# Clearing an attention weight buffer on ScalarE in three pieces instead of by one GpSimd memset

## The chip, the cores and the metric

The kernel runs on one core of a Trainium2 chip. The metric is the device time of one execution in microseconds (us), taken as the median of several runs. The core has five instruction streams that run side by side and wait for one another by semaphores: TensorE (matmuls, "PE" in the profile, its weight loads "PEld"), VectorE ("DVE"), ScalarE ("ACT"), GpSimd ("POOL") and SyncE ("SP"), which issues the DMA transfers.

## The reference

Three layers in a row over 4 sequences of 768 tokens. Only the first one bears on the change.

```python
f = 1.0 / (1.0 + np.exp(-f_logit))
for t in range(S):
    state = f[:, :, t, :, None] * state + np.einsum('bhd,bhe->bhde', k[:, :, t], v[:, :, t])
    y[:, :, t] = np.einsum('bhd,bhde->bhe', q[:, :, t], state)
...
xn = (x - mu) / np.sqrt(var + 1e-06) * g_ln
ch = np.maximum(xn @ w_ch1, 0.0) @ w_ch2
x + ch
...
h = np.maximum(x @ w_in, 0.0)
conv_out += conv_w[k] * hp[:, k:k + S, :]
h * sigmoid(conv_out) @ w_out
```

The first is a gated linear attention with 8 heads of 48 channels. The second is a normalisation with a two-layer network of 384, 1536 and 384 channels and a residual, the third a network with a convolution over three tokens and a gate.

## The kernel before, in words

The 3072 tokens are cut into eight units of 384 tokens, and each unit into three chunks of 128. A unit goes through a *tree* (the attention weights within each chunk, built in six levels of scores, from pairs of tokens up to halves of 64), through *ends* (the attention output `y`, the running state, the normalisation and the transposes that make the next layer's input) and through the *MLP* (`up` and `down`, with the products split into a high and a low half, so three matmuls each). In steady state the MLP of one unit, the ends of the next and the tree of the one after run interleaved.

The order of the work is written out by hand. `START` (L359) is the list for the beginning: a word such as `xn2.0` is the step `xn` with argument 2 of unit 0, and `.a` is the first chunk of unit 0, which goes ahead. `walk` (L401) hands each engine the steps that it has a function for, in the list's order; engines keep that order strictly and wait for one another only by semaphores. `PERIOD` (L324) is the list for the units behind.

`AT[0]` and `AT[1]` (128 x 3 x 8 x 128 numbers each) hold the attention weights of the even and the odd units. Scores are written into parts of them, by VectorE for the first three levels (`mask`, L801) and by ScalarE for the rest (`copy`, L648), and what no level writes has to be zero. The first three units use a buffer that has to be cleared: `AT[0]` for unit 0 by a VectorE memset at the very start (L729), `AT[1]` for unit 1 by a GpSimd memset in its opening (L579), and `AT[0]` once more for unit 2 by a GpSimd memset, step `azero0.2` (L581), when unit 0's three chunks of `y` are finished (`y_done`). From unit 3 on every unit writes the same places as two units before.

The steps that stand near `azero0.2`: on GpSimd `pow2.0` ahead of it (L616, the reciprocal root of the variance of unit 0's last chunk, flag `rstd_ready`), and `near1.1` behind it (L586, three multiplies at L590, L592 and L594 over the tile NEAR of unit 1; the second waits for ScalarE's sigmoid, L643). On VectorE `xn` (L903, XN, waits for `rstd_ready`), `pK` (L783, the K products), `xl` (L914, XL), `pT` and `pQ` (L789 and L794). TensorE's `xnt` (L1101) transposes XN, ScalarE's `xh` (L682) copies the transposes to XH, VectorE's `xl` makes XL, and `up0.0` (L1131) needs XL. Other ScalarE steps there are `xadd` (L669, copies `y` to X), `wlo` (L710, low halves of the weights), `gates` (L635, sigmoids of F) and `ktok` (L676).

Of the kernel before, what the change touches and what calls it, by code (L numbers as in the profile page):

```python
# [27 lines left out]
P = 128  # L28
B, H, S, D = 4, 8, 768, 48
# [141 lines left out]
def phase_a(nc, sbuf, sem, bank, pair, q, k, f, v, near, g_ln, w1, w2, x2d, w3, cw, w4):  # L171
    with ExitStack() as own:
# [69 lines left out]
        const_step = sem("const_step")  # L242
        const_ready = sem("const_ready")
        gap_zero = sem("gap_zero")
        f_ahead, q_ahead, k_ahead = sem("f_ahead"), sem("q_ahead"), sem("k_ahead")
        f_ready = sem("f_ready")
        odd_ready = sem("odd_ready")
# [107 lines left out]
        def placed(text):  # L355
# [12 lines left out]
            copy4.a score5.0 pT4.0 pK5.a warm10.0 pQ4.0 wlo6.0 copy4.0 pow0.0 warm11.0 y0.0 copy5.a ktr0.0  # L368
            wsub9.0 baseQ0.1 kv0.0 pK5.0 pT5.a pT5.0 score0.1 warm12.0 warm13.0 wlo7.0 ktr1.0 pQ5.a pQ5.0
            pK6.a wsub10.0 copy5.0 ktr2.0 pT6.a kv1.0 y1.0 xadd0.0 pQ6.a pK6.0 pow1.0 warm14.0 pT6.0 pow2.0  # L370
            ktok0.0 wsub11.0 wsub12.0 pT0.1 pQ6.0 pQ0.1 azero0.2 score1.1 y2.0 nsum0.1 norm0.0 xnt0.0 kv2.0
            wsub13.0 wsub14.0 mask0.1 whi5.0 st0.0 mask1.1 wlo8.0 pK1.1 ktok1.0 xn0.0 pT1.1 xnt1.0 wsub15.0
            score2.1 xacc0.0 sscale1.0 wlo9.0 pQ1.1 xnt2.0 whi6.0 xacc1.0 st1.0 norm1.0 wlo10.0 sscale2.0
            up0.0 mask2.1 pK2.1 mask3.1 xl0.0 up1.0 pT2.1 xadd1.0 xacc2.0 xn1.0 score3.1 wlo11.0 near1.1
            pQ2.1 gates0.2 norm2.0 down0.0 up2.0 xl1.0 score4.1 st2.0 xn2.0 pK3.1 xl2.0 down1.0 wlo12.0
            whi7.0 mask4.1 pT3.1 up3.0 score5.1 ktok2.0 xh0.0 mask5.1 gates1.2 pQ3.1 xadd2.0 hlo0.0 baseK0.2
            pK4.1 wlo13.0 wlo14.0 pT4.1 pow0.1 pQ4.1 hlo1.0 xh1.0 baseQ0.2 pK5.1 wlo15.0 xh2.0 hhi0.0 pT5.1
            hhi1.0 pQ5.1 hlo2.0 wlv8.0 hlo3.0 down2.0 up4.0 whi8.0 pK6.1 copy3.1 whi9.0 hhi2.0 copy4.1
            down3.0 up5.0 wlv9.0 ktr0.1 y0.1 up6.0 pT6.1 hhi3.0 wlv10.0 pQ6.1 pT0.2 kv0.1 copy5.1 whi10.0
            wlv11.0 hlo4.0 pQ0.2 sscale0.1 hhi4.0 score0.2 xadd0.1 down4.0 norm0.1 up7.0 nsum1.1 neary1.1  # L380
# [20 lines left out]
        def walk(eng, parts):  # L401

            def run(order, mlp, ends, tree):
                for name, arg in order:
                    if name in parts:
                        parts[name](mlp if name in MLP else ends if name in ENDS else tree, arg)

            for (name, arg), where in START:
                if name in parts:
                    part = part_of(where)  # L410
                    parts[name](part if name in TREE else part.u, arg)
            for i in range(1, NU - 2):
                run(PERIOD, Unit(0, i), Unit(0, i + 1), Part(Unit(0, i + 2), WHOLE))
            run(only(MLP + ENDS), Unit(0, NU - 2), Unit(0, NU - 1), None)
            run(LAST, Unit(0, NU - 1), None, None)
# [125 lines left out]
        def gpsimd(pool):  # L541
            count = 0

            def then(ins):

                nonlocal count
                count += 1
                ins.then_inc(const_step, 1)
                pool.wait_ge(const_step, count)

            nc.gpsimd.memset(ID[:], 0.0)
            nc.gpsimd.memset(SELF, 1.0)
            then(nc.gpsimd.memset(MASK[:], 1.0))
            then(nc.gpsimd.affine_select(out=ID[:], in_=ID[:], compare_op=ALU.not_equal, fill=1.0, base=0,
                                         pattern=[[-1, P]], channel_multiplier=1))
            pool.sem_inc(id_ready, 1)
            then(nc.gpsimd.affine_select(out=SELF, in_=SELF, compare_op=ALU.is_ge, fill=0.0, base=0,
                                         pattern=[[-2, HALF], [0, 2]], channel_multiplier=1))
            then(nc.gpsimd.affine_select(out=SELF, in_=SELF, compare_op=ALU.is_ge, fill=0.0, base=0,
                                         pattern=[[2, HALF], [1, 2]], channel_multiplier=-1))  # L560
            pool.sem_inc(const_ready, 1)
            for st in range(MASKED):
                m = 2 << st
                ap = MASK[:, st, :].rearrange("p (n m) -> p n m", m=m)

                then(nc.gpsimd.affine_select(out=ap, in_=ap, compare_op=ALU.is_ge, fill=0.0, base=0,
                                             pattern=[[-2 * m, HALF // m], [0, m]], channel_multiplier=1))

                then(nc.gpsimd.affine_select(out=ap, in_=ap, compare_op=ALU.is_ge, fill=0.0, base=m - 1,
                                             pattern=[[2 * m, HALF // m], [0, m]], channel_multiplier=-1))  # L570

            then(nc.gpsimd.memset(YN[:, 0, 0:HALF], 0.0))
            then(nc.gpsimd.affine_select(out=YN[:, 0, 0:HALF], in_=YN[:, 0, 0:HALF], compare_op=ALU.not_equal, fill=1.0,
                                         base=-1, pattern=[[-2, HALF]], channel_multiplier=1))
            nc.gpsimd.memset(MHALF[:], -0.5)
            nc.gpsimd.memset(GAP[:], 0.0).then_inc(gap_zero, 1)
            nc.gpsimd.memset(ST[0][:], 0.0).then_inc(st_scaled, 1)
            nc.gpsimd.memset(ST[1][:], 0.0).then_inc(const_ready, 1)
            nc.gpsimd.memset(AT[1][:], 0.0).then_inc(const_ready, 1)  # L579

            def azero(*_):  # L581

                pool.wait_ge(y_done, NC)
                nc.gpsimd.memset(AT[0][:], 0.0).then_inc(const_ready, 1)

            def near_(u, c):  # L586
                tt = nc.gpsimd.tensor_tensor
                N = NEAR
                pool.wait_ge(near_in, 16 * nears(u, c + 1))
                tt(N[:, NK], N[:, NQ], N[:, NK], ALU.mult)  # L590
                pool.wait_ge(near_gate, nears(u, c + 1))
                tt(N[:, NF], N[:, NQ], N[:, NF], ALU.mult).then_inc(near_qf, 1)  # L592
                pool.wait_ge(near_qf, nears(u, c + 1))
                tt(N[:, NKO], N[:, NF], N[:, NKO], ALU.mult).then_inc(near_prod, 1)  # L594

            def neary(u, c):
                tt = nc.gpsimd.tensor_tensor
                N = NEAR

                def by_head(ap):  # L600
                    return ap.rearrange("p (h e) -> p h e", h=H)

                if c == 0:
                    pool.wait_ge(v_in[u.par], u.nth(16, 16))
                pool.wait_ge(near_score, nears(u, c + 1))
                tt(by_head(N[:, NQ]), by_head(V[u.par][:, c]), A[:, 0].unsqueeze(2).broadcast_to([P, H, D]), ALU.mult)
                tt(by_head(N[:, NVO]), by_head(N[:, NVO]), A[:, 1].unsqueeze(2).broadcast_to([P, H, D]),
                   ALU.mult).then_inc(near_v, 1)
                pool.wait_ge(near_v, nears(u, c + 1))
                if u.index > 1:  # L610
                    pool.wait_ge(x_ready, u.count(NC, c + 1 - NC))
                elif c == 1:
                    pool.wait_ge(wd_ready, NW - NPE)
                tt(YN[:, c], N[:, NQ], N[:, NVO], ALU.add).then_inc(near_done, 1)

            def pow_(u, c):  # L616
                pool.wait_ge(ve_ready, u.count(NC, c + 1))
                nc.gpsimd.tensor_tensor(RSTD[:, c:c + 1], VE[:, c:c + 1], MHALF[:, c:c + 1],
                                        ALU.pow).then_inc(rstd_ready, 1)

            walk(pool, {"near": near_, "neary": neary, "pow": pow_, "azero": azero})


        def scalar(act):
            act.sem_inc(x2_ready, KT)

            def diag(*_):

                act.wait_ge(id_ready, 1)
                act.wait_ge(g_in, 16)  # L630
                for kt in range(KT):
                    nc.scalar.activation(GD[:, kt], ID[:], ACT.Copy, scale=GLN[:, kt:kt + 1])
                nc.scalar.activation(MINUS, ID[:], ACT.Copy, scale=-1.0).then_inc(gd_ready, 1)

            def gates(p, i):  # L635
                if p.ahead:
# [81 lines left out]
            def xb(*_):  # L718
                act.wait_ge(nxt.xb_in[0], 16)
                for d in range(KT):  # L720
                    nc.scalar.copy(nxt.XBH[0][:, d], nxt.XB[0][:, d]).then_inc(nxt.xbh_ready, 1)

            walk(act, dict(wb=wb, xb=xb, gates=gates, near=near_, copy=copy, xadd=xadd, ktok=ktok, xh=xh, hhi=hhi,
                           xout=xout, diag=diag, whi=whi, wlo=wlo))


        def vector(dve):
# [73 lines left out]
            def mask(p, i):  # L801
                st, g = divmod(i, 2)
                u = p.u
                if g == 0:
                    if st == 0 and u.index in (0, 1, 2):
                        dve.wait_ge(const_ready, u.index + 2)
                    elif st == 0:
                        dve.wait_ge(y_done, u.count(NC, -NC))
                    dve.wait_ge(score_done[p.ahead], u.count(LEVELS, st + 1))
                    if st or u.first:  # L810
                        spare = st + (MASKED + NC) * p.ahead
                        nc.vector.memset(SPARE[:, spare:spare + 1], 0.0)
# [587 lines left out]
```

## Time and profile before

| | us |
|---|---|
| median of 3 runs | 724.51 (724.44 to 724.72) |
| span of the profiled execution, first to last instruction | 725.9 |
| TensorE busy in the span | 706.9 (97%) |
| VectorE busy | 532.4 (73%) |
| ScalarE busy | 313.6 (43%) |
| GpSimd busy | 158.0 (22%) |

The profile comes from one execution. The page has no other time for it than its span, which is 1.4 us above the median of the runs. A row of a timeline gives the start, the duration, the engine, the line, the operation, the tile written and the tile read; idle time of the engine ahead of the row, and what ended it, stand in brackets. The chain of waits follows the work that ended last back through whatever released it.

### The profile page before, as it was taken

Reading aid. Unit: us, or ns where it says so; the run is one execution under the profiler, and the core shown is the slowest. Engines: PE = TensorE matmul, PEld = TensorE weight load, DVE = VectorE, ACT = ScalarE, POOL = GpSimd, SP = SyncE. Lnnn points to the kernel's source line nnn. Section 1 sums busy time; section 2 is a strip of 40 time slices with the busy share of each in tenths; the row PEclk is TensorE's granted clock in tenths of the full one; section 3 lists DMA queues with packets and bytes.
Section 4 is the critical chain, followed back from the end, with each engine's and each line's share of the span. In section 5 each row is a group of like instructions: output and inputs, shape, how many; then the busy total and the mean of one; then the engine's idle time right before and its main releaser. Section 6 shows DMA issues by size and latency. Waiting matters only on the chain.

```text
span 725.9 us, 21086 instructions
## 1 busy us (share of the span) xinstructions
PE 706.9 (97%) x9230; PEld 659.2 (91%) x9230; DVE 532.4 (73%) x990; ACT 313.6 (43%) x604; POOL 158.0 (22%) x174
## 2 busy tenths in 40 slices
PE   5999899999999999999999999999999999999998
PEld 4678799899999999999999999999989999999997
DVE  5879889778868868868867965425387777777764
ACT  3346331431341251251162142124477676776764
POOL 5102313243234323333325315300000000000000
PEclk9999899999999999999999999999999999999999
DMA  8424402332242143232342112135011120220111
GB/s 329 141 89 149 160 3 100 144 122 99 100 165 101 57 166 118 81 121 94 115 156 89 56 59 88 56 114 169 34 38 35 41 76 1 76 75 1 37 39 38
DMA packets 23228, 67.67 MB, mean 93 GB/s; under 512 B 3808, under 2 KB 14816, under 8 KB 23136
## 3 DMA queue, kind: packets, MB, share of 16 engines
q1 hardware_dynamic: 23136, 66.32, 26.4%
q8 instruction: 73, 1.20, 0.7%
q14 instruction: 19, 0.16, 0.1%
HBM read 56.86 MB, written 9.45 MB: 91 GB/s over the span
## 4 chain that ended last, share of the span: by engine, by line
PE 89%; DVE 7%; issue 2%; ACT 1%; DMA 1%; SPq 0%; DVEq 0%; ACTq 0%
PE bank L1127 15%; PE bank L1129 13%; PE bank L1128 13%; PE bank L1322 9%; PE bank L1324 9%; PE bank L1323 9%; PE bank L1020 8%; PE bank L1066 3%; PE bank L956 2%; PE bank L1060 2%; PE bank L1097 1%; PE bank L1036 1%; PE bank L1121 1%; DVE Q L798 1%; PE bank L1111 1%
## 5 line engine op out<-in xcount | busy, mean ns | idle before, releaser
L692 ACT ACTIVATE HHI<-bank 128x384 fp32r<-128x384 f32 x96 | 47.3, 493 | 203.1 <-PE bank L1129 202.9
L1299 DVE SCALAR_TENSOR_TENSOR TB<-HB,CW,TB 128x440 f32<-128x440 f32 x112 | 75.9, 677 | 50.2 <-ACT TB L1262 48.2
L1127 PE MATMUL bank<-XH,W1H 128*128 128x384 f32 x288 | 100.6, 349 | 2.2 <-DVE XL L918 1.6
L1127 PE MATMUL bank<-HHI,W2H 128*128 128x384 f32 x288 | 100.1, 348 | 0.0
L1129 PE MATMUL bank<-XH,W1L 128*128 128x384 f32 x288 | 97.4, 338 | 0.0
L1128 PE MATMUL bank<-XL,W1H 128*128 128x384 f32 x288 | 97.2, 338 | 0.0
L1129 PE MATMUL bank<-HHI,W2L 128*128 128x384 f32 x288 | 96.5, 335 | 0.7 <-issue 0.7
L1128 PE MATMUL bank<-HLO,W2H 128*128 128x384 f32 x288 | 96.4, 335 | 0.0
L922 DVE SCALAR_TENSOR_TENSOR HLO<-bank,HHI 128x384 fp32r<-128x384 f32 x96 | 52.4, 554 | 50.3 <-ACT HHI L692 49.5
L1020 PEld LDWEIGHTS bank<-Q,K 48*64 48x64 f32 x3840 | 65.9, 145 | 14.0 <-issue 13.9
L1020 PE MATMUL bank<-Q,K 48*64 48x32 f32 x3840 | 70.8, 229 | 1.9 <-issue 1.2
L787 DVE TENSOR_TENSOR K<-K,TOT 128x768 f32<-128x768 f32 (+2 forms) x54 | 50.1, 928 | 21.7 <-PE bank L1020 20.9
L1322 PE MATMUL bank<-GHI,W4H 128*128 128x440 f32 x168 | 61.0, 363 | 0.6 <-DVE GLO L1312 0.6
L1322 PE MATMUL bank<-XBH,W3H 128*128 128x442 f32 x168 | 61.2, 364 | 0.3 <-ACT HB L1260 0.3
L1324 PE MATMUL bank<-XBH,W3L 128*128 128x442 f32 x168 | 61.0, 363 | 0.0
L1323 PE MATMUL bank<-XBL,W3H 128*128 128x442 f32 x168 | 60.9, 363 | 0.0
L1324 PE MATMUL bank<-GHI,W4L 128*128 128x440 f32 x168 | 60.7, 361 | 0.0
L1323 PE MATMUL bank<-GLO,W4H 128*128 128x440 f32 x168 | 60.6, 361 | 0.0
L1127 PEld LDWEIGHTS bank<-XH,W1H 128*128 128x128 f32 x288 | 54.8, 190 | 4.2 <-DVE XL L918 2.2
L1127 PEld LDWEIGHTS bank<-HHI,W2H 128*128 128x128 f32 x288 | 54.0, 188 | 1.6
L1128 PEld LDWEIGHTS bank<-XL,W1H 128*128 128x128 f32 x288 | 54.8, 190 | 0.0
L1129 PEld LDWEIGHTS bank<-XH,W1L 128*128 128x128 f32 x288 | 54.8, 190 | 0.0
(129 smaller groups left out, 1388.1 us busy)
## 6 DMA issues: line engine op xcount, KB each, us to landing
NEAR<-near SPq DMA_DIRECT2D x21, 960.0 KB, 4.7
K<-k SPq DMA_DIRECT2D x7, 768.0 KB, 4.9
F<-f SPq DMA_DIRECT2D x7, 768.0 KB, 6.2
Q<-q SPq DMA_DIRECT2D x7, 768.0 KB, 4.8
V<-v SPq DMA_DIRECT2D x8, 576.0 KB, 6.2
x2d<-X SPq DMA_DIRECT2D x8, 576.0 KB, 4.4
XB<-x2d SPq DMA_DIRECT2D x6, 663.0 KB, 6.0
out<-OB SPq DMA_DIRECT2D x6, 660.0 KB, 4.7
```

The costliest lines, as they stand in the source:

```text
L692: nc.scalar.activation(HHI[:, g % RA], ub[g % 2][:, 0:T], ACT.Relu).then_inc(hh_ready, 1)
L787: tt(blocks(Kc, 1 << st, 0), blocks(Kc, 1 << st, 0), spread(p, st, 1), ALU.mult)
L922: nc.vector.scalar_tensor_tensor(out=HLO[:, g % RA], in0=ub[g % 2][:, 0:T], scalar=0.0, in1=HHI[:, g % RA].bitcast(F32), op0=ALU.max, op1= ...
L1020: ins = mm(scores[half, par, at:at + QUARTER], K[u.par][rows, c, j, half], right[:, :, 1, :], start=True, stop=True)
L1066: ins = mm(pair[0][half, par, D * j:D * j + D], AT[u.par][:, c, h, half], V[u.par][:, c, D * h:D * h + D], start=new and j == 0, stop=True ...
L1127: mm(dst, ah, bh, start=start, stop=False, **kw)
L1128: mm(dst, ah, bl, start=False, stop=False, **kw)
L1129: return mm(dst, al, bh, start=False, stop=stop, **kw)
L1299: nc.vector.scalar_tensor_tensor(out=TB[:, g % RB], in0=HB[:, g % RB, tap:tap + TB_], scalar=CW[:, g, tap:tap + 1], in1=TB[:, g % RB], op0 ...
L1322: mm(dst, ah, bh, start=start, stop=False, **kw)
L1323: mm(dst, ah, bl, start=False, stop=False, **kw)
L1324: return mm(dst, al, bh, start=False, stop=stop, **kw)
```

## The change

The GpSimd step is taken out. A ScalarE step of the same name clears the buffer in three pieces, one chunk each, as a copy of one zero element of the tile GAP, spread over 1024 columns. Each piece waits for its own chunk of unit 0's `y` to be finished, the first also for GAP to have been cleared. The three steps stand at three places of `START`. VectorE's first mask of unit 2 waits for the three pieces, by a semaphore of their own. The new lines move all that follows by some lines.

```diff
-            ktok0.0 wsub11.0 wsub12.0 pT0.1 pQ6.0 pQ0.1 azero0.2 score1.1 y2.0 nsum0.1 norm0.0 xnt0.0 kv2.0
-            wsub13.0 wsub14.0 mask0.1 whi5.0 st0.0 mask1.1 wlo8.0 pK1.1 ktok1.0 xn0.0 pT1.1 xnt1.0 wsub15.0
+            ktok0.0 wsub11.0 wsub12.0 pT0.1 pQ6.0 pQ0.1 score1.1 y2.0 nsum0.1 norm0.0 xnt0.0 kv2.0
+            wsub13.0 wsub14.0 mask0.1 whi5.0 st0.0 mask1.1 wlo8.0 azero0.2 pK1.1 ktok1.0 xn0.0 pT1.1 xnt1.0 wsub15.0
...
-            up0.0 mask2.1 pK2.1 mask3.1 xl0.0 up1.0 pT2.1 xadd1.0 xacc2.0 xn1.0 score3.1 wlo11.0 near1.1
+            up0.0 mask2.1 pK2.1 mask3.1 xl0.0 up1.0 pT2.1 xadd1.0 azero1.2 xacc2.0 xn1.0 score3.1 wlo11.0 near1.1
...
-            pK4.1 wlo13.0 wlo14.0 pT4.1 pow0.1 pQ4.1 hlo1.0 xh1.0 baseQ0.2 pK5.1 wlo15.0 xh2.0 hhi0.0 pT5.1
+            pK4.1 wlo13.0 wlo14.0 pT4.1 pow0.1 pQ4.1 hlo1.0 xh1.0 baseQ0.2 pK5.1 wlo15.0 azero2.2 xh2.0 hhi0.0 pT5.1
...
-            def azero(*_):
-
-                pool.wait_ge(y_done, NC)
-                nc.gpsimd.memset(AT[0][:], 0.0).then_inc(const_ready, 1)
...
-            walk(pool, {"near": near_, "neary": neary, "pow": pow_, "azero": azero})
+            walk(pool, {"near": near_, "neary": neary, "pow": pow_})
...
+            def azero(_, c):
+
+                act.wait_ge(y_done, c + 1)
+                if c == 0:
+                    act.wait_ge(gap_zero, 1)
+                nc.scalar.copy(AT[0][:, c].rearrange("p h t -> p (h t)"),
+                               GAP[:, 0, 0:1].broadcast_to([P, H * C])).then_inc(at_clear, 1)
...
-                    if st == 0 and u.index in (0, 1, 2):
+                    if st == 0 and u.index in (0, 1):
                         dve.wait_ge(const_ready, u.index + 2)
+                    elif st == 0 and u.index == 2:
+                        dve.wait_ge(at_clear, NC)
```

GpSimd's order before, from `neary0.1` of unit 1 on; RSTD is written by `pow`, NEAR by `near1.1`:

```order
L614 TENSOR_TENSOR YN<-NEAR 128x384 [waits near_v]
L618 TENSOR_TENSOR RSTD<-VE,MHALF 128x1 [waits ve_ready] x3
L584 MEMSET AT 128x3072 [waits y_done]
L590 TENSOR_TENSOR NEAR<-NEAR 128x384 [waits near_in]
L592 TENSOR_TENSOR NEAR<-NEAR 128x384 [waits near_gate]
L594 TENSOR_TENSOR NEAR<-NEAR 128x384 [waits near_qf]
```

and in the changed kernel, at the same place:

```order
L610 TENSOR_TENSOR YN<-NEAR 128x384 [waits near_v]
L614 TENSOR_TENSOR RSTD<-VE,MHALF 128x1 [waits ve_ready] x3
L586 TENSOR_TENSOR NEAR<-NEAR 128x384 [waits near_in]
L588 TENSOR_TENSOR NEAR<-NEAR 128x384 [waits near_gate]
L590 TENSOR_TENSOR NEAR<-NEAR 128x384 [waits near_qf]
```

The memset is gone, and the three multiplies of `near1.1` follow `pow2.0` directly.

ScalarE's order before, from `gates1.1` to the first two HHI of unit 0; XH is written by `xh`, W2L by `wlo`, X by `xadd`:

```order
L641 ACTIVATE F<-F 128x1024 [waits f_in]
L674 COPY X<-bank 128x384 [waits y_done]
L712 CAST W2L<-bank 128x384 [waits wp_done] x2
L687 CAST XH<-bank 128x3x128 [waits xnt_done]
L712 CAST W2L<-bank 128x384 [waits wp_done]
L687 CAST XH<-bank 128x3x128 [waits xnt_done]
L692 ACTIVATE HHI<-bank 128x384 [waits down_done,up_done] x2
```

and in the changed kernel:

```order
L645 ACTIVATE F<-F 128x1024 [waits f_in]
L678 COPY X<-bank 128x384 [waits y_done]
L716 CAST W2L<-bank 128x384 [waits wp_done] x2
L691 CAST XH<-bank 128x3x128 [waits xnt_done]
L716 CAST W2L<-bank 128x384 [waits wp_done]
L636 COPY AT<-GAP 128x1024 [waits y_done]
L691 CAST XH<-bank 128x3x128 [waits xnt_done]
L696 ACTIVATE HHI<-bank 128x384 [waits down_done,up_done] x2
```

The third piece has come in between the last W2L and the last XH of unit 0. The first piece stands ahead of the second KTOK copy, the second one right behind the X copy of the second chunk.

## Rows read from the trace of the kernel before

**Rows 1.** The page, busy time by engine, share of the span, instructions.

```profile
PE 706.9 (97%) x9230; PEld 659.2 (91%) x9230; DVE 532.4 (73%) x990; ACT 313.6 (43%) x604; POOL 158.0 (22%) x174
```

**Rows 2.** Chain of waits, 74 to 90 us: start, duration, what.

```profile
74.39 2.33 DVE XN L911
76.72 1.67 DVE K L787
...
78.39 0.57 DVE XL L918
...
79.69 0.32 PE bank L1128
...
84.67 0.33 PE bank L1121 x3
84.99 1.53 PE bank L1020 x96
86.53 0.37 PE bank L1127
...
89.85 0.17 PE bank L1020
```

**Rows 3.** Order of time on TensorE around the first up-projection.

```profile
76.77 0.59 PE L1111 MATMUL bank<-ID,XN 128*128 128x128 f32 x3 [1.81 <-DVE XN L911]
...
79.01 0.69 PE L1127 MATMUL bank<-XH,W1H 128*128 128x384 f32 x1 [1.00 <-DVE XL L918]
```

**Rows 4.** Order of time on GpSimd around the memset.

```profile
73.84 2.66 POOL L584 MEMSET AT<- 128x3072 f32 x1
76.46 1.10 POOL L590 TENSOR_TENSOR NEAR<-NEAR 128x384 f32<-128x384 f32 x1
77.53 1.71 POOL L592 TENSOR_TENSOR NEAR<-NEAR 128x384 f32<-128x384 f32 x1
```

**Rows 5.** All instances of XN's line: duration in ns, min/median/max.

```profile
L911 DVE TENSOR_SCALAR XN<-X,MV,RSTD x24: 473/480/2326, 62.2 to 473.6; 128x384 f32<-128x384 f32 x24
```

**Rows 6.** Order of time on GpSimd in steady state.

```profile
194.16 1.00 POOL L590 TENSOR_TENSOR NEAR<-NEAR 128x384 f32<-128x384 f32 x1
```

**Rows 7.** Order of time on VectorE at the same place.

```profile
194.29 1.09 DVE L911 TENSOR_SCALAR XN<-X,MV,RSTD 128x384 f32<-128x384 f32 x1
```

**Rows 8.** By stretch: length, busy time by engine, clock, DMA share, GB/s.

```profile
76.77:77.43 0.66, 0.66 (x5) 0.66 (x6) 0.66 (x1) 0.03 (x1) 0.66 (x1) 0.78 0.99 391
79.01:83.96 4.95, 4.95 (x15) 4.95 (x16) 4.58 (x8) 0.49 (x1) 1.23 (x2) 0.50 0.20 83
...
141.00:145.00 4.00, 2.64 (x58) 2.08 (x57) 2.85 (x4) 2.97 (x8) 0.73 (x1) 1.00 0.02 7
```

**Rows 9.** Order of time on ScalarE around the three new places.

```profile
59.83 0.59 ACT L680 COPY KTOK<-bank 128x512 f32<-128x512 f32 x1 [2.39 <-PE bank L1036]
...
64.62 0.48 ACT L712 CAST W1L<-bank 128x384 fp32r<-128x384 f32 x1 [0.87 <-PE bank L957]
65.39 0.52 ACT L646 ACTIVATE NEAR<-NEAR 128x384 f32<-128x384 f32 x1 [0.29 <-DMA NEAR<-near]
...
69.42 0.48 ACT L687 CAST XH<-bank 128x384 fp32r<-128x384 f32 x1 [1.40 <-PE bank L1111]
...
72.99 0.48 ACT L712 CAST W2L<-bank 128x384 fp32r<-128x384 f32 x1 [0.34 <-PE bank L957]
...
77.40 0.48 ACT L687 CAST XH<-bank 128x384 fp32r<-128x384 f32 x1 [3.93 <-PE bank L1111]
```

**Rows 10.** Groups by form on ScalarE, 0 to 160 us: busy us, mean ns, idle before.

```profile
L641 ACT ACTIVATE F<-F 128x1024 f32<-128x1024 f32 x4 | 4.2, 1055 | 1.1 <-DMA F<-f 1.1
```

**Rows 11.** Order of time on VectorE behind the stretch.

```profile
81.53 0.96 DVE L798 TENSOR_TENSOR Q<-Q,TOT 128x768 f32<-128x768 f32 x1
...
108.12 1.01 DVE L826 TENSOR_TENSOR AT<-bank,MASK 64x384 f32<-64x384 f32 x2 [0.71 <-PE bank L1020]
```

More of the change, by code:

```diff
@@ L244, in phase_a @@
         gap_zero = sem("gap_zero")
+        at_clear = sem("at_clear")
         f_ahead, q_ahead, k_ahead = sem("f_ahead"), sem("q_ahead"), sem("k_ahead")
@@ L721, in xb @@
                     nc.scalar.copy(nxt.XBH[0][:, d], nxt.XB[0][:, d]).then_inc(nxt.xbh_ready, 1)
-            walk(act, dict(wb=wb, xb=xb, gates=gates, near=near_, copy=copy, xadd=xadd, ktok=ktok, xh=xh, hhi=hhi,
+            walk(act, dict(azero=azero, wb=wb, xb=xb, gates=gates, near=near_, copy=copy, xadd=xadd, ktok=ktok, xh=xh, hhi=hhi,
                            xout=xout, diag=diag, whi=whi, wlo=wlo))
```

## The prediction

> **What bounds the kernel now.** Times are read on the profiled execution, whose span of 725.9 us lies 1.4 us above the median of the three runs, 724.51 us; I work out differences inside the span and take them from the median. A measurement of this kernel can tell about 0.2% from no change, which is 1.45 us.
>
> I looked first at the page's busy line [rows 1]. TensorE is busy for 97% of the span, so a change away from TensorE pays only where TensorE waits. The second view is the chain of waits around the removed memset [rows 2]. It leaves TensorE and runs through VectorE: the normalisation XN of unit 0's last chunk takes 2.33 us, then a K product of unit 1 takes 1.67 us, then XL, and only then the first up-projection matmul begins, at 79.01. The third view is TensorE's own order of time [rows 3]: it idles 1.81 us until 76.77, waiting for XN, and another 1.00 us until 79.01, waiting for XL.
>
> Why is XN so slow? The median of its 24 instances is 480 ns and the maximum, this one, 2326 [rows 5]. GpSimd's order of time [rows 4] has the memset of AT[0] from 73.84 to 76.50; XN starts at 74.39, inside it, and ends at 76.72, 0.22 us after the memset. In steady state the same thing shows smaller: a GpSimd multiply lasts from 194.16 to 195.16 [rows 6], and the XN that starts inside it takes 1.09 us and ends at 195.38 [rows 7], again 0.22 us after. So XN cannot run beside a GpSimd instruction that started first; it waits for that one and then runs.
>
> The last view is the granted clock by stretch [rows 8]. It falls inside 76.77 to 77.43 (0.78 is a mixture of 1.00 and 0.50), right after the idle 1.81 us, and is 0.50 from 79.01 to 83.96; later stretches, such as 141 to 145, have 1.00. So these matmuls run on the lower of the two levels, 1.2 GHz, and take 0.32 us each on the chain, where the 18 from 86.53 to 89.85 take 3.32 us, 0.18 each [rows 2].
>
> **The change part by part.** *Removed from GpSimd:* the memset, 2.66 us. The three multiplies of near1.1 are next in that queue and move into its place. Their input and the sigmoid that they need were there long before (that sigmoid ran at 65.39 [rows 9]), so the first starts at 73.84, where the memset did. It takes 1.00 us when nothing holds it up [rows 6], so it ends at 74.84, and XN at 74.84 + 0.22 = 75.06 in place of 76.72. That is **1.66 us** earlier. The bounds: XN not blocked at all would end at 74.39 + 0.48 = 74.87, a gain of 1.85; blocked by all three multiplies it would lose 0.34 (a rival, below). I take 1.66, since rows 6 and 7 are this very pair of instructions.
>
> *The K product behind XN* took 1.67 us on the chain beside the first multiply, which began at 76.46 and ended at 77.56; in XN's place GpSimd's next one then waited for K in turn and took 1.71 [rows 4]. The engines took turns. Now K meets the second multiply in the same way, so I leave its 1.67. Bounds: a free K takes 0.96, as the Q product of equal size does [rows 11], and then XL is held by ScalarE's XH, which gives another 0.5 us at most; nothing is lost if it stays.
>
> By the Trainium skill ("SBUF — State Buffer", Who interferes with whom), GpSimd and VectorE share one pair of ports as an exclusive lock, and a VectorE instruction with two inputs from SBUF is held up only by GpSimd instructions that read SBUF, not by those that only write. This speaks against the change, because a memset that only writes gives way to multiplies that read. By it the K product, which the memset could not have held up, meets a reader now; but the trace has it meeting one already, the first multiply, so the sum is 1.66 us by the row, and by the rule 1.66 too if turns are taken and a loss of 0.34 if they are not.
>
> *TensorE behind it.* XN's transposes start about 75.1, XL ends 1.66 us earlier and the up-projection starts at 79.01 − 1.66 = 77.35. TensorE's idle time from 74.96 (76.77 − 1.81) on becomes 0.15 us ahead of the transposes. Between its two waits TensorE worked for 79.01 − 1.00 − 76.77 = 1.24 us, partly at the low clock; so 1.0 us is left idle behind them, or 1.3 if that work takes 0.9 at the full clock. Together 1.2 to 1.5, where it was 1.81 + 1.00 = 2.81.
>
> *The clock.* From 79.01 to score level 3 of unit 1 at 84.99 [rows 2] are 5.98 us, for 18 matmuls and three transposes. The next 18 take 3.32 at the full clock, the transposes 0.33 [rows 2]. If the clock no longer falls, 5.98 − 3.65 = **2.33 us** go as well. Will it stay? The nearest rows on both sides: the fall came behind one idle piece of 1.81 us [rows 3, 8]; from 141 to 145 TensorE was busy for 2.64 us, so it idled for 1.36, and the clock stayed at 1.00 [rows 8]. The new idle time, 0.15 and then 1.0 to 1.3, is nearest to the row that held. I take the clock as staying; ends of this term: 0 to 2.33.
>
> *What is late next.* Score level 3 needs the Q product that ended at 81.53 + 0.96 = 82.49 [rows 11]; 1.66 earlier that is 80.83, while TensorE gets there at 77.35 + 3.65 = 81.00. So the product is in time by 0.2 us, and the whole gain is 1.66 + 2.33, about **4.0 us**. From there on TensorE is nearly always busy, and loads are released by progress, so I let the gain stand to the end.
>
> *Added to ScalarE:* three copies of 128x1024. No row shows a copy from one broadcast element. A 128x1024 sigmoid takes 1055 ns [rows 10], which I take, being the same engine and size; a third of the memset, 0.89 us, bounds it below, two 128x512 copies of 0.59 us, 1.18, above [rows 4, 9]. Their waits cost nothing, because ScalarE has passed the same counts of finished chunks in the X copies ahead of each. The first lies in 2.39 us of idle time ahead of the copy at 59.83 [rows 9]. The second goes into 0.87 us ahead of 64.62 and pushes that copy by 0.2, which the 0.29 ahead of 65.39 absorbs [rows 9]. The third runs from 73.47 to about 74.5, and XH behind it, at 77.40 before [rows 9], is now wanted at 75.74: cover 1.2 us. So this part costs 0. *VectorE's changed wait:* unit 2's first mask runs at 108.12 [rows 11], more than 30 us after the third copy: 0.
>
> **Rivals.** *The clock falls all the same.* For it: no row shows the clock holding through a single idle piece of 1.0 to 1.3 us while it is still at 1.00. Then the gain is 1.66 if the slow stretch moves along with the work; if it stays where it is, 1.66 us more of work falls into it at half speed, and 0.83 is left. Time 722.8 to 723.7, about 723.2. By the Trainium skill ("TensorE: Matmul & The Clock Gate", Part 1) the monitor's beat runs free of the kernel's start, so runs could differ in it; the three times of before, within 0.28 us, show no such spread.
>
> *The multiplies only take the memset's place.* If GpSimd starts its three without a turn for VectorE, they end at 73.84 + 3.00 and XN at 77.06, 0.34 later than before; K is then 0.71 shorter at best, TensorE idles longer and the clock falls. Time 724.51 − 0.37 to 724.51 + 0.34, so 724.1 to 724.9: no change. Against it: K got its turn between two multiplies [rows 4].
>
> *Slower: the third copy holds up XH.* ScalarE works in order, and XH stands right behind that copy; XL, the up-projection and the clock hang on XH. It decides from 75.74 − 73.47 = 2.27 us a copy, over twice the row. The second copy has 0.87 + 0.29 + 1.40 = 2.56 us of idle time up to the XH at 69.42 [rows 9]. At 4.5 us a copy they are late by 2.2 and 1.9 us, 4.1 together, against 1.66 won: 2.5 slower with the clock down, about 727. Only a broadcast source that is read several times slower than a plain one would do this.
>
> **How the numbers follow.** The forecast (port freed, clock stays) gets 0.60 and lies from 719.9 to 721.2, at 724.51 − 4.0 = 720.5. The clock that falls gets 0.25, about half of it below 723.06, the bound of 0.2%. No turns gets 0.10, slow copies 0.05. Faster is 0.60 + 0.12 = 0.72, the same 0.13 + 0.10 = 0.23, slower 0.05. The range goes from 719.8, for the K product set free, to 724.0, for a clock that falls and the edge of no turns.
>
> **What would show it.** XN at about 0.7 us in place of 2.33 and a K product near 1.7; the near1.1 multiplies starting at 73.8; three ScalarE copies of about 1.06 us, none followed by a late XH; the up-projection starting near 77.4 with 0.18 us between matmuls and a clock of 1.00. A start at 77.4 with 0.32 us between matmuls means the first rival, XN near 2.7 us the second, a copy over 2.3 us the third. If all steps show and the time stands near 724, the gain was given back later at a wait that I took as relative.

## The result, and the profile after

The changed kernel takes 720.49 us, the median of 22 runs (717.53 to 725.85); the kernel before, run in turn with it on the same chip, takes 724.82 us (22 runs, 721.49 to 728.73). The ratio is 0.9942, with a 95% interval from 0.9922 to 0.9963: it is faster by 4.2 us, by anything from 2.7 to 5.7. The forecast was 720.5. Ratios here and below are of fast runs, without one run of 1066.74 and one of 1126.57 us, at granted clocks of 0.62 and 0.56, in two of the experiments.

The profiled execution of the changed kernel took 722.64 us in all, of which its span is 720.9. Its busy line answers to [rows 1]:

```profile
PE 701.8 (97%) x9230; PEld 654.6 (91%) x9230; DVE 531.4 (74%) x990; ACT 316.3 (44%) x607; POOL 153.6 (21%) x173
```

GpSimd is 4.4 us less busy, ScalarE 2.7 more, TensorE 5.1 less for the same 9230 matmuls: more of them ran at the higher clock.

GpSimd's order of time, for [rows 4] (start, duration, engine, line, operation, tile written and read, in brackets the idle time ahead):

```profile
70.51 0.55 POOL L614 TENSOR_TENSOR RSTD<-VE,MHALF 128x1 f32<-128x1 f32 x1 [6.13 <-DVE VE L907]
71.03 1.00 POOL L586 TENSOR_TENSOR NEAR<-NEAR 128x384 f32<-128x384 f32 x1
71.98 1.11 POOL L588 TENSOR_TENSOR NEAR<-NEAR 128x384 f32<-128x384 f32 x1
73.17 1.59 POOL L590 TENSOR_TENSOR NEAR<-NEAR 128x384 f32<-128x384 f32 x1
```

VectorE's, at the same place and at the Q product of [rows 11]:

```profile
71.55 0.69 DVE L917 TENSOR_SCALAR XN<-X,MV,RSTD 128x384 f32<-128x384 f32 x1
72.16 1.75 DVE L791 TENSOR_TENSOR K<-K,TOT 128x768 f32<-128x768 f32 x1
73.92 0.56 DVE L924 TENSOR_TENSOR XL<-bank,XH 128x384 fp32r<-128x384 f32 x1
...
76.67 0.96 DVE L802 TENSOR_TENSOR Q<-Q,TOT 128x768 f32<-128x768 f32 x1
```

XN takes 0.69 us where it took 2.33 [rows 2]. It ends at 72.24, 0.21 us behind GpSimd's first multiply, as it ended 0.22 behind the memset. The K product keeps its length, beside the second multiply now.

TensorE's, for [rows 3]:

```profile
72.30 0.55 PE L1117 MATMUL bank<-ID,XN 128*128 128x128 f32 x3 [0.18 <-DVE XN L917]
...
74.53 0.45 PE L1133 MATMUL bank<-XH,W1H 128*128 128x384 f32 x1 [1.36 <-DVE XL L924]
74.81 0.34 PE L1134 MATMUL bank<-XL,W1H 128*128 128x384 f32 x1
...
78.21 1.60 PE L1026 MATMUL bank<-Q,K 48*64 48x32 f32 x96
```

and the clock by stretch, for [rows 8] (stretch and length; busy time of PE, PEld, DVE, ACT, POOL; granted clock; DMA share; GB/s):

```profile
72.30:74.53 2.23, 0.87 (x6) 0.63 (x7) 2.22 (x4) 0.48 (x1) 2.15 (x2) 1.00 1.02 381
74.53:78.21 3.68, 3.68 (x22) 3.48 (x22) 3.60 (x8) 0.72 (x2) 0.23 (x1) 1.00 0.66 268
```

The idle time ahead of XN's transposes went from 1.81 to 0.18, the one ahead of the first up-projection from 1.00 to 1.36, and the clock stays at 1.00, its upper level. The up-projection reaches score level 3, which starts at 78.21, in 3.68 us; before it took 5.92 by the same starts (5.98 on the chain [rows 2]), at half speed (a granted clock of 0.50, 1.2 GHz) up to 83.96 [rows 8].

ScalarE's, for [rows 9]: the three new copies, the KTOK copy behind the first, the sigmoid that follows a weight copy behind the second, the XH behind the third.

```profile
54.59 1.05 ACT L636 COPY AT<-GAP 128x1024 f32<-128x1024 f32 x1
57.12 0.59 ACT L684 COPY KTOK<-bank 128x512 f32<-128x512 f32 x1 [1.47 <-PE bank L1042]
...
60.93 1.05 ACT L636 COPY AT<-GAP 128x1024 f32<-128x1024 f32 x1
...
62.59 0.52 ACT L650 ACTIVATE NEAR<-NEAR 128x384 f32<-128x384 f32 x1 [0.20 <-DMA NEAR<-near]
...
70.52 1.05 ACT L636 COPY AT<-GAP 128x1024 f32<-128x1024 f32 x1
72.88 0.48 ACT L691 CAST XH<-bank 128x384 fp32r<-128x384 f32 x1 [1.31 <-PE bank L1117]
```

None of them makes these late: all three still wait for something else, 1.47, 0.20 and 1.31 us.

**Where the time went, in the pair of traces.** The changed part can be cut out by two events: the start of `pow2.0` (the last RSTD of unit 0, on GpSimd) and the start of score level 3 of unit 1 on TensorE. I call this *the stretch*. Before, it runs from 73.35 to 84.99, 11.64 us; after, from 70.51 to 78.28 on the chain of waits, 7.77 us. That is 3.87 us less. But the spans differ by 5.0. `pow2.0` itself starts 2.84 us sooner (of the change only two ScalarE copies run ahead of it, and they could only make it later), and behind score level 3 the changed kernel takes 1.7 us longer. Whether these two belong to the change is a question for more traces.

### The profile page after: what moved, and what is told of

Its sections match the earlier page's. It is cut to its first block, busy times and chain, and to the rows that moved or that the text cites. A ratio compares the mean times of both kernels' runs of the same rounds, so it can differ in the third digit from the quotient of the medians.

```text
span 720.9 us, 21089 instructions
## 1 busy us (share of the span) xinstructions
PE 701.8 (97%) x9230; PEld 654.6 (91%) x9230; DVE 531.4 (74%) x990; ACT 316.3 (44%) x607; POOL 153.6 (21%) x173
## 4 chain that ended last, share of the span: by engine, by line
PE 85%; DVE 10%; issue 3%; ACT 1%; DMA 1%; SPq 0%; DVEq 0%; ACTq 0%
PE bank L1133 14%; PE bank L1135 12%; PE bank L1134 12%; PE bank L1328 9%; PE bank L1330 9%; PE bank L1329 9%; PE bank L1026 7%; PE bank L1072 3%; DVE Q L802 2%; PE bank L962 2%; PE bank L1066 2%; DVE ST L886 1%; PE bank L1103 1%; PE bank L1127 1%; PE bank L1042 1%
## 5 line engine op out<-in xcount | busy, mean ns | idle before, releaser
L1026 PEld LDWEIGHTS bank<-Q,K 48*64 48x64 f32 x3840 | 64.2, 142 | 14.6 <-issue 14.5
L1026 PE MATMUL bank<-Q,K 48*64 48x32 f32 x3840 | 69.1, 226 | 2.8 <-DVE Q L802 1.3
L1134 PEld LDWEIGHTS bank<-HLO,W2H 128*128 128x128 f32 x288 | 54.1, 188 | 0.0
```

The lines of the kernel that those rows point to most:

```text
L1026: ins = mm(scores[half, par, at:at + QUARTER], K[u.par][rows, c, j, half], right[:, :, 1, :], start=True, stop=True)
L1134: mm(dst, ah, bl, start=False, stop=False, **kw)
```

## The experiments

Two theories stand against each other. *Port and clock*: XN waits for whatever GpSimd instruction started before it; the shorter one frees 1.66 us, and because TensorE then idles in smaller pieces its clock stays up, for some 2.2 us more. *Port alone*: the clock's fall has its own times, and its absence in the trace of after was luck. *Port* is only a word for what the rows show, that some VectorE instructions wait until one of GpSimd's has ended. The ratios are to runs of the kernel before on the same chip: 33 of them for the first four experiments (median 724.18 us), 29 for the next four (724.54), 23 for the last two (723.83). For each trace I read the stretch, its first part (`pow2.0` to the first up-projection matmul), its second part (from there to score level 3), TensorE's two idle pieces, and the time from score level 3 to the end.

| kernel (of this trace) | `pow2.0` at | XN | K | first part | second part | stretch | idle pieces | half speed in it | score level 3 to end |
|---|---|---|---|---|---|---|---|---|---|
| before | 73.35 | 2.33 | 1.74 | 5.66 | 5.92 | 11.58 | 1.81, 1.00 | 6.83 us | 640.9 |
| before, again | 69.26 | 2.33 | 1.75 | 5.66 | 5.74 | 11.40 | 1.82, 0.70 | 6.83 us | 642.3 |
| after | 70.51 | 0.69 | 1.75 | 4.02 | 3.68 | 7.70 | 0.18, 1.36 | none | 642.7 |
| after, again | 67.70 | 0.69 | 1.75 | 4.03 | 5.18 | 9.21 | 0.18, 1.37 | 3.41 us | 641.4 |
| after, third time | 67.66 | 0.69 | 1.75 | 4.03 | 3.66 | 7.68 | 0.18, 1.36 | none | 643.4 |
| no clearing | 69.76 | 0.69 | 1.75 | 4.03 | 5.22 | 9.25 | 0.18, 1.37 | 3.41 us | 642.2 |
| memset late | 69.07 | 0.69 | 1.75 | 4.03 | 3.68 | 7.71 | 0.17, 1.37 | none | 641.1 |
| multiplies wait | 67.96 | 0.48 | 0.95 | 3.29 | 3.68 | 6.96 | 0, 0.83 | none | 643.2 |
| after, filled | 72.54 | 0.69 | 1.75 | 4.03 | 3.67 | 7.70 | 0.17, 0.67 | none | 641.3 |
| before, filled | 69.12 | 2.33 | 1.74 | 5.66 | 3.65 | 9.31 | 0.77, 1.36 | none | 643.0 |
| memset twice | 65.95 | 2.33 | 0.94 | 5.13 | 6.22 | 11.35 | 1.82, 0.61 | 6.83 us | 642.3 |
| multiplies wait, filled | 67.51 | 0.48 | 0.95 | 3.29 | 3.68 | 6.96 | 0, 0.13 | none | 641.2 |

(Here the starts are those of the order of time, which lie up to 0.07 us ahead of those on the chain.)

**Both kernels again.** No edit.

> The kernel before, unchanged, for a second trace and more times. The measure that I use throughout is the stretch from the start of the last RSTD of unit 0 on GpSimd to the start of score level 3 of unit 1 on TensorE, 11.64 us in the first trace of before and 7.77 in that of after. Theory (the port held by the memset costs 1.66 us and the fall of the clock behind it up to 2.33): XN again about 2.3 us, the stretch again 11 to 12 us where the clock falls in it, about 9.3 where it does not. Rival (the 4.3 us between the medians are the luck of when the clock first rises, 49.8 us in the first trace of before and 43.2 in that of after): the stretch differs from trace to trace by itself, and the times of this kernel spread as far as the two medians lie apart.

> The changed kernel, unchanged, for a second trace and more times. Theory: 0.992 to 0.996 of the kernel before, XN about 0.7 us, and the stretch from the last RSTD to score level 3 of unit 1 about 7.8 us if the clock stays, 9 to 10 if it falls. Rival (luck of the clock at the start): ratio 0.998 to 1.002.

Measured: before 723.28 us (12 runs), ratio to the runs of before beside it 0.9982 (0.9952 to 1.0012); after 720.72 us (12 runs), 0.9955 (0.9924 to 0.9987). By stretch, before first, then after:

```profile
72.64:79.47 6.83, 6.09 (x20) 5.70 (x21) 6.44 (x11) 0.97 (x2) 3.51 (x3) 0.50 0.44 184
```

```profile
71.67:75.08 3.41, 3.35 (x10) 3.35 (x11) 3.12 (x8) 0.07 (x1) 0.29 (x1) 0.50 0.72 296
75.08:77.00 1.92, 1.92 (x18) 1.72 (x19) 1.43 (x2) 0.74 (x2) 0.00 (x0) 1.00 0.02 7
```

XN and the first part repeat to 0.01 us. The clock does not: in this trace of after it falls when the idle piece of 1.37 us ends, to the lower level of 1.2 GHz, for 3.41 us, half as long as in either trace of before. The second part is 5.18 us, so here the clock gave back only 0.6 of its 2.1 to 2.3. The times of before do spread as the rival said, from 721.70 to 729.17 us, wider than the two medians lie apart; but the stretch repeats, and the ratio of after stays below 1 with its whole interval.

**Without the clearing** (unit 2's masks wait for `y_done` alone).

```diff
-            ... mask1.1 wlo8.0 azero0.2 pK1.1 ...
+            ... mask1.1 wlo8.0 pK1.1 ...
-            ... pT2.1 xadd1.0 azero1.2 xacc2.0 ...
+            ... pT2.1 xadd1.0 xacc2.0 ...
-            ... pK5.1 wlo15.0 azero2.2 xh2.0 ...
+            ... pK5.1 wlo15.0 xh2.0 ...
-                        dve.wait_ge(at_clear, NC)
+                        dve.wait_ge(y_done, NC)
```

> The changed kernel without the three ScalarE copies: the buffer of unit 2 is not cleared at all, so old scores stay in it, and VectorE's first mask of unit 2 waits for unit 0's three chunks of y only. Theory (the copies lie in idle time and cost nothing): the stretch from the last RSTD to score level 3 of unit 1 within 0.2 us of that of the changed kernel, ratio to before 0.992 to 0.996. Rival (the copies delay something and eat a part of the gain): the stretch or the time shorter than the changed kernel's by over 0.5 us.

Measured: 719.91 us (10 runs), 0.9926 (0.9901 to 0.9952). Its first part of 4.03 us is that of the changed kernel, and with the same fall of 3.41 us its stretch of 9.25 is that of the trace above, 9.21. So the three copies cost nothing in the stretch. The median is 0.8 us below that of the change on the same chip, more than the 0.5 that the rival asked for, but the two intervals overlap widely: in the whole time a price of the copies is neither shown nor excluded.

**The memset moved, and still on GpSimd** (from before: the step goes behind `near1.1`).

```diff
-            ... pQ0.1 azero0.2 score1.1 ...
+            ... pQ0.1 score1.1 ...
-            ... wlo11.0 near1.1
+            ... wlo11.0 near1.1 azero0.2
```

> The kernel before with the GpSimd memset kept, but moved in GpSimd's order from ahead of the three multiplies of near1.1 to behind them. Theory (what counted was only that the memset held the port when XN came): XN about 0.7 us as in the changed kernel, the stretch from the last RSTD to score level 3 of unit 1 about 7.8 to 8.3 us, ratio 0.992 to 0.997; ScalarE plays no part. Rival (the memset blocks VectorE wherever it stands): a VectorE instruction between 76 and 80 us grows by 1 to 2.7 us, the stretch stays above 9 us and the ratio above 0.998.

Measured: 719.94 us (12 runs), 0.9942 (0.9915 to 0.9968). GpSimd, then VectorE:

```profile
69.07 0.55 POOL L618 TENSOR_TENSOR RSTD<-VE,MHALF 128x1 f32<-128x1 f32 x1 [6.17 <-DVE VE L901]
69.58 1.00 POOL L590 TENSOR_TENSOR NEAR<-NEAR 128x384 f32<-128x384 f32 x1
...
73.27 2.66 POOL L584 MEMSET AT<- 128x3072 f32 x1
```

```profile
70.11 0.69 DVE L911 TENSOR_SCALAR XN<-X,MV,RSTD 128x384 f32<-128x384 f32 x1
70.72 1.75 DVE L787 TENSOR_TENSOR K<-K,TOT 128x768 f32<-128x768 f32 x1
...
75.25 0.96 DVE L798 TENSOR_TENSOR Q<-Q,TOT 128x768 f32<-128x768 f32 x1
```

The same memset takes the same 2.66 us, 3.7 us further back in the queue, and everything of the change is there: XN 0.69, first part 4.03, and a ratio equal to that of the change. In its new place it costs the stretch nothing: the Q product that starts inside it takes its usual 0.96. The gain is the place, not the engine.

**Memset twice** (from before: a second memset of the same buffer right behind the first, ordered by a semaphore).

```diff
+                nc.gpsimd.memset(AT[0][:], 0.0).then_inc(at_step, 1)
+                pool.wait_ge(at_step, 1)
                 nc.gpsimd.memset(AT[0][:], 0.0).then_inc(const_ready, 1)
```

> The kernel before with the GpSimd memset done twice in a row. Theory (XN waits for what GpSimd started first): if XN gets its turn between the two memsets, XN stays 2.3 us and the K product, which has two inputs from SBUF, is not held up by the second memset or is held up by 2 us at most; if it gets no turn, XN is 5 us and the first up-projection 8.3 us after the last RSTD. Either way the order of turns is seen. Rival (XN's 2.33 us has nothing to do with the memset's length): XN 2.33 us, K 1.75 us and 5.66 us as before.

One run, 721.32 us. GpSimd, then VectorE:

```profile
66.45 2.66 POOL L585 MEMSET AT<- 128x3072 f32 x1
69.17 2.75 POOL L587 MEMSET AT<- 128x3072 f32 x1
71.89 1.12 POOL L593 TENSOR_TENSOR NEAR<-NEAR 128x384 f32<-128x384 f32 x1
```

```profile
67.00 2.33 DVE L914 TENSOR_SCALAR XN<-X,MV,RSTD 128x384 f32<-128x384 f32 x1
69.24 0.94 DVE L790 TENSOR_TENSOR K<-K,TOT 128x768 f32<-128x768 f32 x1
...
73.24 1.54 DVE L801 TENSOR_TENSOR Q<-Q,TOT 128x768 f32<-128x768 f32 x1
```

XN waits for one memset and no more: its 2.33 us are those of the kernel before, and it ends (69.33) inside the second. (The second waits for a semaphore that the first sets, so this alone would not show a turn taken from an instruction that was ready.) The K product runs its 0.94 us inside the second memset (69.17 to 71.92) and is not held up at all, while beside the reading multiplies it took 1.75 in the traces of before and after. The Trainium skill ("SBUF — State Buffer", Who interferes with whom) says just this of a VectorE instruction with two SBUF inputs: GpSimd's reads hold it up, its writes don't. The trace agrees, 1.75 against 0.94 us. XN is another case: the memset, which only writes, stretches it from 0.48 to 2.33 us, and no run shows why it is held up where K is not. The first part is even 0.53 us shorter than before, because K is free; the idle piece of 1.82 us and the fall of 6.83 us remain, and later the Q product pays at the multiplies, 1.54 in place of 0.96.

**The multiplies wait** (from after: `near1.1` also waits until the K product and its successors up to the Q product are done).

```diff
+                if u.index == 1 and c == 1:
+                    pool.wait_ge(prep_ready[0], u.count(PREPS, 4))
```

> The changed kernel, in which GpSimd starts the three multiplies of near1.1 only when VectorE has finished the Q product of level 3 of unit 1, so that neither XN nor the K product behind it meets one. Theory (the port is also what makes the K product 1.75 us): XN 0.48, K 0.96, the first up-projection 3.4 to 3.6 us after the start of the last RSTD where the changed kernel has 4.03, TensorE's idle piece ahead of it under 1.2 us, the stretch to score level 3 about 7.2 us and the clock staying more often; ratio to before 0.990 to 0.995, a little better than the change. Rival (the K product is slow by itself there, or the multiplies do the same harm later): K still 1.7 us or the stretch 7.7 us or more, ratio as the change or worse.

Measured: 719.91 us (12 runs), 0.9950 (0.9918 to 0.9982). VectorE, then GpSimd:

```profile
69.00 0.48 DVE L919 TENSOR_SCALAR XN<-X,MV,RSTD 128x384 f32<-128x384 f32 x1
69.40 0.95 DVE L793 TENSOR_TENSOR K<-K,TOT 128x768 f32<-128x768 f32 x1
...
76.59 1.35 DVE L793 TENSOR_TENSOR K<-K,TOT 128x768 f32<-128x768 f32 x1 [0.33 <-PE bank L1028]
```

```profile
74.43 1.00 POOL L588 TENSOR_TENSOR NEAR<-NEAR 128x384 f32<-128x384 f32 x1 [5.92 <-DVE Q L804]
75.39 1.75 POOL L590 TENSOR_TENSOR NEAR<-NEAR 128x384 f32<-128x384 f32 x1
```

With nothing of GpSimd's beside them XN takes its median of 0.48 [rows 5] and K 0.95, and the first part takes 3.29 us, a little less than the 3.4 to 3.6 expected. The stretch is 0.74 us shorter than that of after, and the clock holds. The multiplies meet a later K product instead (1.35 us), and the time of the whole does not show the 0.74.

**The idle pieces filled.** Matmuls whose result nobody reads go into TensorE's wait: from before, three pairs ahead of XN's transposes; from after, two pairs ahead of the first up-projection.

```diff
-                    mm(bank[2][:, 0:T], ...)
+                    mm((bank[2] if i < 15 else yb)[:, 0:T], ...)
...
-            score2.1 xacc0.0 sscale1.0 ...
+            score2.1 xacc0.0 warm15.0 warm16.0 warm17.0 sscale1.0 ...
...
-            ... xnt2.0 whi6.0 xacc1.0 st1.0 ...
+            ... xnt2.0 whi6.0 xacc1.0 warm15.0 warm16.0 st1.0 ...
```

> The kernel before, memset in its place, with six matmuls of zeros added on TensorE ahead of XN's transposes: they fill most of the idle 1.81 us there. This leaves the port as it was and takes the idle time away. Theory (port and clock are two terms): XN still 2.33 us and the first up-projection 5.66 us after the last RSTD, but the clock falls in no or fewer traces, and the stretch is about 9.3 us in place of 11.5; ratio to before 0.995 to 0.998. Rival (the clock falls for another reason, or XN's wait is TensorE's doing): the stretch 11 us or more.

> The changed kernel with four matmuls of zeros added on TensorE, into a PSUM bank that is free there, between X's transposes and the first up-projection: they fill most of the idle 1.37 us. Theory (the idle piece is what makes the clock fall in two of the four traces so far that have XN unblocked): no fall between the last RSTD and score level 3, the stretch 7.7 us, ratio 0.991 to 0.995. Rival (the fall does not hang on that piece): a fall behind it all the same, the stretch 9.2 us.

Measured: before, filled 722.22 us (12 runs), 0.9973 (0.9948 to 0.9998); after, filled 719.39 us (12 runs), 0.9936 (0.9910 to 0.9963). TensorE of before, filled, and its clock:

```profile
70.48 1.30 PE L964 MATMUL bank<-HLO 128*128 128x384 f32 x6
72.55 0.55 PE L1111 MATMUL bank<-ID,XN 128*128 128x128 f32 x3 [0.77 <-DVE XN L911]
...
74.78 0.44 PE L1127 MATMUL bank<-XH,W1H 128*128 128x384 f32 x1 [1.36 <-DVE XL L918]
```

```profile
74.80:78.50 3.70, 3.70 (x25) 3.50 (x28) 3.62 (x7) 0.78 (x2) 1.22 (x2) 1.00 0.22 91
```

XN still takes 2.33 us and the first part still 5.66, but with the idle 1.81 us cut to 0.77 the clock does not fall, and the second part is 3.65. The mean granted clock of the runs bears this out beyond the one trace: the commonest value is 0.993 with the filling (6 of 12 runs, the profiled one among them) and 0.987 to 0.988 without it (47 of 97 runs of before: the 33, 29 and 23, and the 12 of before, again), and one fall of 6.83 us costs 6.83 / 2 / 723 = 0.005 of the mean. So the fall hangs on that idle piece, and the clock's term can be had without the port's. In after, filled, the port is as in after, 0.67 us are left idle ahead of the up-projection, and the second part is 3.67. That one trace without a fall does not show what the filling did there, because three of the five traces without it have no fall either.

**Both additions together, and the change once more.** The wait of the multiplies and the two pairs on top of after; and after without an edit. (What the expectation calls the second LayerNorm multiply are the multiplies of `near1.1`.)

> Both additions on top of the change: the second LayerNorm multiply of GpSimd waits for the keys (as in the run with the wait alone), and two idle-filling matmuls stand ahead of the first up-projection (as in the run with them alone). If the port and the clock are separate terms here, the stretch from the last RSTD multiply of unit 0 to score level 3 of unit 1 is 6.9 to 7.0 us with full clock all through, as the wait alone gave where the clock did not fall (6.96), and XN and K run 0.5 and 0.95 us; a fall of the clock in it speaks against the idle pieces as its cause. For the whole time: 719.2 to 719.9 if the 0.7 us of the wait reach the end, 719.9 to 720.7, as the change itself, if the held-up multiplies take them back in the attention that follows.

> The change as it is, on the same chip. Port term unchanged: 4.0 us from the last RSTD multiply of unit 0 to the first up-projection. The clock is the open part: two of the four traces with this order and no fill have a fall of 3.41 us behind the piece of 1.37 us idle, two have none. So the stretch is either 7.7 us (no fall) or 9.2 us (a fall of 3.41 us); a fall of 6.83 us, as in the two traces of the kernel before, would put 11 us of the old cost back to the order and not to XN's waiting.

Measured: both together 719.58 us (12 runs), 0.9939 (0.9904 to 0.9973); the change 721.28 us (12 runs), 0.9962 (0.9928 to 0.9997). The stretch with both, then with the change:

```profile
67.00:70.80 3.80, 3.67 (x111) 3.06 (x110) 3.39 (x12) 1.90 (x3) 0.55 (x1) 1.00 1.05 407
70.80:74.48 3.68, 3.68 (x22) 3.48 (x22) 3.60 (x7) 0.72 (x2) 0.50 (x1) 1.00 0.85 348
```

```profile
67.66:71.69 4.03, 2.48 (x89) 1.96 (x81) 3.97 (x8) 1.54 (x3) 3.95 (x4) 1.00 1.03 387
71.69:75.35 3.66, 3.66 (x22) 3.46 (x22) 3.58 (x8) 0.72 (x2) 0.23 (x1) 1.00 0.69 283
```

With both, TensorE is busy for 3.67 of 3.80 us ahead of the up-projection, and the stretch is 6.96 us, the shortest of all. The time has the lowest median of this chip, but the intervals of the two overlap widely: this version may be a little faster than the change, and the runs do not show it.

## Why the prediction was right

**The port, right to 0.03 us.** Memset out, a multiply in: 1.66 us forecast; the first part fell from 5.66 to 4.02 or 4.03 in all six traces with this order of GpSimd and no added wait, 1.63 to 1.64 less. XN, forecast at about 0.7, took 0.69. The K product, left at 1.67 by turn-taking, takes 1.67 on the chain; set free beside the second memset, it made the first part 0.53 shorter, where the prediction's bound was 0.5. The rival without turns is refuted by XN's place between two multiplies: it ended at 72.24, inside the second one (71.98 to 73.09), which had nothing left to wait for but its place in the queue.

**TensorE's idle pieces, right.** Forecast 0.15 and then 1.0 to 1.3, measured 0.18 and 1.36.

**The clock: right as a mechanism, wrong as one case out of two.** The step said "I take the clock as staying", worth 2.33 us. Where it stays, the second part is 3.66 to 3.68 against 5.74 and 5.92 before, so 2.1 to 2.3 us. But it stays only in part of the executions. Of five traces with these idle pieces (three of the change, no clearing, memset late) three keep the clock and two have 3.41 us of half speed, which leave 0.6 us of the term. The mean granted clock of whole executions covers more runs, but it counts falls in the opening too, and not the time ahead of the first clock record. It is 0.995 at best in the 97 runs of before next to the experiments, so every one of them had at least the 0.005 of one fall of 6.83 us; it reaches 0.999 or more in 7 of the 46 runs of the change, which had no such fall once the clock was up. How often the change keeps its clock in the stretch the mean does not tell: its third trace keeps it there with a mean of 0.993, and the trace without clearing has its 3.41 us there with 0.998. The rival "the clock falls all the same" priced its case at 0.83 to 1.66 of gain; with the fall shortened to 3.41 us it is 11.49 − 9.21 = 2.3 (11.49 is the mean stretch of the two traces of before). So both cases happen to the same kernel, and the expected gain is a mean over them: the stretch of the three traces of the change is 8.20 us in the mean, 3.3 less than before. The three ratios of the change, 0.9942, 0.9955 and 0.9962, make 4.2, 3.3 and 2.8 us, 3.4 in the mean. That the first measurement fell on 720.49 beside a forecast of 720.5 is partly luck.

**Q in time, the copies free, no wait on VectorE, right.** The Q product ended at 77.63 and score level 3 began without a wait; the forecast margin of 0.2 us was about 0.6. The copies took 1.05 us each against 1.055 forecast, and the trace without them has the same stretch. The slower rival needed 2.27 us a copy, and is out.

**Wrong: that the runs do not differ.** The prediction set the free-running beat aside with "the three times of before, within 0.28 us, show no such spread". Three runs were too few: 22 runs of the same kernel cover 7.2 us. The table shows where most of it comes from. `pow2.0` starts anywhere from 65.95 to 73.35, in no order that follows the kernels, and the matmuls that prepare the weights in the opening show a reason. Two such matmuls of before, then two of the second trace of after:

```profile
47.63 1.09 PE L957 MATMUL bank<-W1H,HHI 128*128 128x384 f32 x1
...
51.38 0.63 PE L957 MATMUL bank<-W1H,HHI 128*128 128x384 f32 x1
```

```profile
31.00 1.09 PE L963 MATMUL bank<-W1H,HHI 128*128 128x384 f32 x1
...
35.64 0.63 PE L963 MATMUL bank<-W1H,HHI 128*128 128x384 f32 x1
```

In before the matmul at 47.63 still takes 1.09 us, the slow form, and the next one 0.63; in the other trace the change comes between 31.00 and 35.64. In the traces' own records the granted clock rises for the last time in the opening at 49.83 and at 34.12, both ahead of anything that the change touches (in the first trace of after, at 43.16). The profile grants 1.00 ahead of its first clock record, where these matmuls are slow all the same, so in the opening read their lengths. Over the twelve traces the two latest of these rises (48.90 in after, filled, and 49.83) go with the two latest starts of `pow2.0`, 72.54 and 73.35, and the four earliest (34.12 to 34.66) with starts from 67.51 to 67.96. The Trainium skill ("TensorE: Matmul & The Clock Gate", Part 1) says that the clock's monitor does not start afresh with a kernel, so that the transition moves from run to run, by half a microsecond either way. The traces agree that it moves, but by far more: these two rises lie 15.7 us apart. What moves it is not shown. The 2.84 us by which `pow2.0` came sooner in the profiled pair fit this and need nothing of the change: the second trace of before starts it at 69.26, sooner than the first of after at 70.51.

**The gain stands to the end, right in the mean.** From score level 3 to the end, the two traces of before take 640.9 and 642.3 us, the three of the change 642.7, 641.4 and 643.4. The difference of the means, 0.9 us, is smaller than the 2 us by which traces of one kernel differ; that part of it is given back is not excluded. What such a loss looks like, in the trace of after, on VectorE and on TensorE:

```profile
229.77 1.69 DVE L802 TENSOR_TENSOR Q<-Q,TOT 128x768 f32<-128x768 f32 x1
```

```profile
231.61 1.60 PE L1026 MATMUL bank<-Q,K 48*64 48x32 f32 x96 [0.52 <-DVE Q L802]
```

A Q product meets GpSimd's multiplies, takes 1.69 in place of 0.96, and TensorE waits 0.52 for it. Why this meeting falls differently from trace to trace was not tried.

## What to carry to other kernels

Look at what runs on GpSimd when a VectorE instruction of the critical path starts: where it takes several times its median, the cure can be a different place in GpSimd's queue and not another engine (the memset alone, moved by three instructions, gave the same ratio of 0.994). Where TensorE's idle time is followed by half speed, count the idle piece at the price of the slow matmuls behind it, here 1.81 us of idle and 2.2 us of slowness. An idle piece between those that were always followed by it and those that never were (here 1.36 us) is a case that happens in some runs and not in others: forecast it as a mean of the two. Before you call three close times a small spread, run more of them: this kernel's runs cover 7 us, and one pair of traces showed 5.0 us where the stretch that was changed held 3.9.

## What the runs showed of the hardware

- VectorE gets its turn between two GpSimd instructions even when the second is ready: XN (0.69 us) ended 0.21 us behind GpSimd's first multiply, inside the second.
- XN, which reads one tile of full size, is held up by a GpSimd memset that only writes: 2.33 us, or 1.85 more than with nothing beside it.
- A K product with two SBUF inputs runs at full speed beside a GpSimd memset (0.94 us) and takes 1.75 beside GpSimd multiplies that read.
- A ScalarE copy of one element spread over 1024 columns takes 1.05 us, as long as a sigmoid of that size [rows 10].
- The lower clock lasted 6.83 us behind an idle piece of 1.81 or 1.82 us, in all three such traces. Behind one of 1.36 or 1.37 it lasted 3.41 us in two traces, and the clock stayed up in four.
